# Seven products instead of plain ones for four pairs of another block of the second MLP, with the weight sums made beside the attention

**Trace summary.** How to read it: one execution, slowest core, us unless ns; L and a number is a source line. 1 busy time by engine, 2 the same in 40 slices (tenths; PEclk the granted TensorE clock), 3 DMA queues, 4 the chain that set the end, 5 groups by cost and what they waited for, 6 DMA issues and landing times.

```text
span 979.5 us, 15849 instructions
## 1 busy us (share of the span) xinstructions
PE 972.3 (99%) x5726; PEld 935.7 (96%) x5726; DVE 645.2 (66%) x1049; ACT 436.8 (45%) x747; POOL 714.8 (73%) x717
## 2 busy tenths in 40 slices
PE   8999999999999999999999999999999999999998
PEld 8999999899999999999999999999899999999998
DVE  6888888965445587765884555555555555567665
ACT  6777777885546354453444722333222213031210
POOL 5965555699998796995869998999933662586531
DMA  7354443616769777556755546786977777497631
GB/s 213 96 145 139 140 139 116 244 65 251 271 227 357 309 272 294 223 194 270 289 207 183 201 161 259 279 302 234 378 299 266 278 283 257 166 382 281 224 118 65
DMA packets 53134, 222.34 MB, mean 227 GB/s; under 512 B 22977, under 2 KB 25537, under 8 KB 38209
## 3 DMA queue, kind: packets, MB, share of 16 engines
q1 hardware_dynamic: 52832, 221.10, 62.4%
q10 hardware_dynamic: 224, 0.23, 0.1%
HBM read 154.73 MB, written 66.58 MB: 226 GB/s over the span
## 4 chain that ended last, share of the span: by engine, by line
PE 96%; DVE 3%; issue 0%; DVEq 0%
PE ab_ps L1011 20%; PE y_ps L1061 14%; PE d_ps L1011 12%; PE y_ps L1065 10%; PE b_ps L1011 7%; PE y_ps L1036 7%; PE num_ps L926 6%; PE proj_ps L826 5%; PE kv_ps L847 5%; PE a_ps L1011 5%; PE b_ps L1036 2%; PE q_tr_ps L908 2%; PE a_ps L1036 1%; PE kv_ps L841 1%; DVE row_max L1375 1%; DVE den L1391 1%
## 5 line engine op out<-in xcount | busy, mean ns | idle before, releaser
L1011 PE MATMUL ab_ps<-x_ops,up_w 128*128 128x384 f32 x1140 | 216.4, 335 | 1.1 <-DVE hid L1506 0.6
L1011 PEld LDWEIGHTS ab_ps<-x_ops,up_w 128*128 128x128 f32 x1140 | 199.6, 188 | 2.6 <-DVE hid L1506 0.9
L479 POOL TENSOR_TENSOR g_split<-hid,g_split 128x384 fp32r<-128x384 f32 x112 | 110.7, 1021 | 79.1 <-ACT g_split L1284 59.7
L1550 DVE TENSOR_TENSOR x<-y_ps,x 128x384 f32<-128x384 f32 (+1 forms) x180 | 107.8, 601 | 86.7 <-PE y_ps L1061 56.9
L1011 PE MATMUL d_ps<-x_ops,up_w 128*128 128x384 f32 x720 | 144.1, 334 | 0.0
L1061 PE MATMUL y_ps<-g_split,dn_w 128*128 128x384 f32 x768 | 135.1, 334 | 0.0
L1061 PEld LDWEIGHTS y_ps<-g_split,dn_w 128*128 128x128 f32 x768 | 133.3, 188 | 0.0
L1011 PEld LDWEIGHTS d_ps<-x_ops,up_w 128*128 128x128 f32 x720 | 126.5, 188 | 0.0
L1506 DVE TENSOR_TENSOR hid<-ab_ps,hid 128x384 f32<-128x384 f32 x114 | 63.5, 557 | 76.3 <-PE ab_ps L1011 76.1
L1065 PE MATMUL y_ps<-dn_w,g_split 128*128 128x512 f32 x432 | 100.0, 390 | 0.0
L1506 DVE TENSOR_TENSOR hid<-d_ps,hid 128x384 f32<-128x384 f32 x120 | 66.9, 557 | 48.4 <-PE d_ps L1011 48.1
(11 more groups left out here) (117 smaller groups left out, 1784.7 us busy)
## 6 DMA issues: line engine op xcount, KB each, us to landing
up_w<-up_kept SPq DMA_DIRECT2D x40, 1792.0 KB, 8.0
up_kept<-up_w SPq DMA_DIRECT2D x20, 1792.0 KB, 8.6
dn_w<-dn_kept SPq DMA_DIRECT2D x28, 1024.0 KB, 5.0
dn_kept<-dn_w SPq DMA_DIRECT2D x14, 1024.0 KB, 6.6
dn_w<-sum_kept SPq DMA_DIRECT2D x14, 1024.0 KB, 7.3
d_raw<-w_out SPq DMA_DIRECT2D x24, 512.0 KB, 5.6
sum_kept<-x SPq DMA_DIRECT2D x12, 512.0 KB, 3.6
q_in<-q_t SPq DMA_DIRECT2D x8, 576.0 KB, 4.0
```

What stands on the lines that cost most here:

```text
L479: nc.gpsimd.tensor_tensor(g_split[:, q % 2, 1, at, :], hid[:, u % 3, at, :], g_split[:, q % 2, 0, at, :].bitcast(F32), ALU.subtract).then_ ...
L1011: mm = nc.tensor.matmul(bank[side(u)], up_w[u % 3][:, wp, a, k * P:(k + 1) * P], x_ops[:, i, xp, k, :], start=i < 3 and k == 0 and m == 0, ...
L1550: nc.vector.tensor_tensor(to, of, to, ALU.add).then_inc(y_summed, 1)
```

**Old kernel.**

- time, median of 3 runs: 981.89 us (981.68 to 982.23)
- the profiled execution: 981.35 us, of which the span is 979.5 us
- PE busy: 972.3 us, 99% of the span
- DVE, ACT, POOL busy: 645.2, 436.8, 714.8 us
- granted TensorE clock: 1.00
- down products, first kind, plain: `y_ps` L1061 (8 results of 384 columns): 768 matmuls
- down products, second kind, plain: `y_ps` L1065 (6 results of 512 columns): 432 matmuls
- down products by seven: L1036: 588 matmuls (378 + 126 + 84, by the tile written)
- chain that ended last: PE 96%, DVE 3%

**Task.**

```python
def _attn_ref(q, k, v, w_phi):          # q, k, v: (4, 8, 576, 64), w_phi: (64, 128)
    def phi(x):
        proj = np.einsum('bhsd,df->bhsf', x, w_phi)
        proj = proj - np.max(np.abs(proj), axis=-1, keepdims=True)
        return np.concatenate([np.exp(proj), np.exp(-proj)], axis=-1)
    q_p, k_p = (phi(q), phi(k))
    kv = np.einsum('bhsf,bhsd->bhfd', k_p, v)
    z = np.sum(k_p, axis=2)
    num = np.einsum('bhsf,bhfd->bhsd', q_p, kv)
    den = np.einsum('bhsf,bhf->bhs', q_p, z)[..., None] + 1e-06
    return (num / den).astype(np.float32)

def _moe_ref(x, w_in, w_out):           # x: (2304, 512), w_in: (512, 2048), w_out: (2048, 512)
    r = np.maximum(x @ w_in, 0.0)
    return ((r * r) @ w_out).astype(np.float32)

def _moe2_ref(x, w_gate, w_val, w_out): # w_gate, w_val: (512, 1536), w_out: (1536, 512)
    gate = 1.0 / (1.0 + np.exp(-(x @ w_gate)))
    return (gate * (x @ w_val) @ w_out).astype(np.float32)
```

**Patch.**

- `SEVENS` becomes `(0, 6, 4, 0, 4, 4)`: the first four pairs of block 4 take `down_seven`. The two pairs left in that block take the plain product with eight results of 384 columns (weights stationary), where all six had taken the one with six results of 512 columns; block 4's output is then stored turned, and the host turns it back.
- The four weight sums of the second MLP move from block 4 to the attention. Attention units 1 to 4 now carry two sums each, units 5 and 6 one. The first three of the second MLP have their top part and their rest made one unit later. The tops are on DVE, which replaces ACT there.
- In the pair after the last seven pair, POOL takes the two gating multiplications from DVE. The differences of the next block's inputs are made by POOL in that pair, if the block had seven pairs.
- DVE's last hidden sum of a pair of the second MLP moves, in the second pair of a block, from behind the second combination to behind the fourth.

```diff
...
@@ -59,10 +58,10 @@
     YN = 2 * KC
     ON = TB // P
     OPS = 7
-    SEVENS = (0, 6, 4, 0, 0, 4)
+    SEVENS = (0, 6, 4, 0, 4, 4)
     SUMMED = max(SEVENS[:NB])
     SUMMED2 = SEVENS[-1]
-    TURNED = 2 * NB - 1
+    SUMS = SUMMED + SUMMED2
     assert 2 * D == P and DF == P and TILES == 9 and KC == 4 and DM == 512 and NB * TB == TOKENS
 
     up_kept = nc.dram_tensor("up_kept", [PREP_UP, P, 2 * OPS * 256], F32, kind="Internal").ap()
...
@@ -167,9 +165,8 @@
         def sums_of(k):
 
 
-            if k < SUMMED:
-                return t_sums, t_tops
-            return (a_raw[:, i].rearrange("p (a b) c -> p a (b c)", a=2) for i in range(2))
+            t = (BATCHES - 1 - waits_a_unit(k)) * SEQ
+            return x[:, 0:2, t:t + DM], x[:, 2:4, t:t + DM]
 
         def op_source(q, i):
 
...
@@ -290,17 +293,34 @@
 
         def results(q):
 
-            return YN if q < Q2 or block_of(q)[0] == TURNED else ON
+            return YN if q < Q2 or SEVENS[block_of(q)[0]] else ON
 
         def turned(q):
             return results(q) == YN
 
-        def summed_beside(n):
-
-
-            q = pair_of(n) - Q2 - (NB - 2) * PAIRS[1]
-            k = {0: 0, **{j + 1: j for j in range(1, SUMMED2)}}.get(q) if n >= U2 else None
-            return None if k is None else SUMMED + k
+        def sums_beside(u):
+
+
+            if not 1 <= u <= SUMMED:
+                return ()
+            return (2 * u - 2, 2 * u - 1) if u <= SUMMED2 else (SUMMED2 + u - 1,)
+
+        def summed(k):
+
+            return (k % 2, k // 2) if k < 2 * SUMMED2 else (0, k - SUMMED2)
+
+        def waits_a_unit(k):
+
+
+            mlp, pair = summed(k)
+            return mlp == 1 and pair < SUMMED2 - 1
+
+        def stored_ahead(k):
+
+            mlp, pair = summed(k)
+            if mlp == 1:
+                return (1, 32 * pair) if waits_a_unit(k) else (0, 32 * SUMMED2)
+            return (0, 32 * pair) if pair < SUMMED2 else (1, 32 * SUMMED2) if pair == SUMMED2 else (0, 32 * pair)
 
         def block_of(q):
 
@@ -324,6 +344,8 @@
 
             if blk == 0:
                 return range(4) if p == 5 else ()
+            if blk >= NB and SEVENS[blk]:
+                return ()
             at = p - PAIRS[blk // NB] + (4 if blk == NB else 5)
             return range(2 * at, 2 * at + 2) if 0 <= at < 2 else ()
 
...
@@ -409,24 +429,32 @@
                 nc.gpsimd.tensor_tensor(s4, a12, s2, ALU.subtract).then_inc(t_set, 1)
 
             def weight_sums_rest(k):
-                pool.wait_ge(t_hi, k + 1)
+                mlp, pair = summed(k)
+                pool.wait_ge(t_hi[mlp], pair + 1)
                 sums, tops = sums_of(k)
                 for i in range(2):
                     r = nc.gpsimd.tensor_tensor(sums[:, i, :].bitcast(F32R), sums[:, i, :], tops[:, i, :],
                                                 ALU.subtract)
-                r.then_inc(t_lo, 1)
+                r.then_inc(t_lo[mlp], 1)
 
             def unit(u, nxt, late):
                 nxt(True, 0)
                 nxt(True, 1)
-                if 1 <= u <= SUMMED:
-                    weight_sums(u - 1)
+                for k in sums_beside(u)[:1]:
+                    weight_sums(k)
                 late(0)
                 nxt(True, 2)
                 nxt(False, 0)
-                if 1 <= u <= SUMMED:
-                    weight_sums_rest(u - 1)
+                for k in sums_beside(u)[:1]:
+                    weight_sums_rest(k)
+                for k in sums_beside(u - 1)[1:]:
+                    if waits_a_unit(k):
+                        weight_sums_rest(k)
                 nxt(False, 1)
+                for k in sums_beside(u)[1:]:
+                    weight_sums(k)
+                    if not waits_a_unit(k):
+                        weight_sums_rest(k)
                 late(1)
                 nxt(False, 2)
 
@@ -524,6 +552,8 @@
                 t = blk % NB
                 if i == 0:
                     pool.wait_ge(x_lo, OPS * blk)
+                    if blk > NB and SEVENS[blk - 1]:
+                        pool.wait_ge(op_lo, OPS * sevens(Q2 + PAIRS[1] * (blk - NB)))
                     if blk >= NB:
                         pool.wait_ge(y_summed, y_before(PAIRS[0] * (t + 1)))
                 for k in range(2):
...
@@ -589,15 +619,10 @@
                     if ends:
                         for i in range(early):
                             x_rest(blk + 1, i)
-                    k = summed_beside(n)
-                    if k is not None and n == units_of(q)[0]:
-                        weight_sums(k)
-                    elif k is not None:
-                        weight_sums_rest(k)
+                    if gates_by_pool(q) and n == units_of(q)[-1]:
+                        gate(n, 0)
+                        gate(n, 1)
                     if seven(q) and n == units_of(q)[-1]:
-                        if q >= Q2:
-                            gate(n, 0)
-                            gate(n, 1)
                         for i in range(3):
                             hidden_sum(q, i)
                         for i in range(OPS):
@@ -605,6 +630,9 @@
                     elif n == units_of(q)[-1]:
                         for j in range(4):
                             g_rest(q, j)
+                    if blk >= NB and blk + 1 < 2 * NB and SEVENS[blk] == p > 0 and n == units_of(q)[-1]:
+                        for i in range(4):
+                            differ(blk + 1, i)
                     if ends:
                         for i in range(early, OPS):
                             x_rest(blk + 1, i)
...
@@ -748,9 +775,19 @@
                 for s in range(2):
                     sp.wait_ge(k_lo, CUTS * (2 * b + s + 2))
                     load_k(2 * b + s + 2)
-                    if 1 <= 2 * b + s < SUMMED:
-                        keep_sums(2 * b + s - 1)
-                        load_for_sums(2 * b + s)
+                    mine = sums_beside(2 * b + s)
+                    for k in mine[1:]:
+                        load_for_sums(k)
+                    for k in mine[:1]:
+                        keep_sums(k)
+                    for k in sums_beside(2 * b + s - 1)[1:]:
+                        if waits_a_unit(k):
+                            keep_sums(k)
+                    for k in mine[-1:]:
+                        load_for_sums(k + 1)
+                    for k in mine[1:]:
+                        if not waits_a_unit(k):
+                            keep_sums(k)
                     sp.wait_ge(q_lo, CUTS * (2 * b + s + 2))
                     load_q(2 * b + s + 2)
                     sp.wait_ge(kv_done, 2 * (2 * b + s) + 2)
...
@@ -1405,15 +1430,21 @@
                 late(0, 2)
                 shift(u, 3, False)
                 shift(u, 4, False)
-                if 1 <= u <= SUMMED:
-                    weight_sums_top(u - 1)
+                for k in sums_beside(u)[:1]:
+                    weight_sums_top(k)
                 nxt(0)
+                for k in sums_beside(u - 1)[1:]:
+                    if waits_a_unit(k):
+                        weight_sums_top(k)
                 nxt(1)
                 late(1, 0)
                 late(1, 1)
                 nxt(2)
                 nxt(3)
                 nxt(4)
+                for k in sums_beside(u)[1:]:
+                    if not waits_a_unit(k):
+                        weight_sums_top(k)
                 late(1, 2)
 
             def first_blocks_top(u):
@@ -1554,7 +1585,7 @@
                 at = (slice(1, 3), slice(3, 4))[j]
                 dve.wait_ge(sig_set, (u - U2) // 2 + 1)
                 dve.wait_ge(sum_set, 5 * u + 4 + j)
-                if seven(pair_of(u) - 1):
+                if gates_by_pool(pair_of(u) - 1):
                     dve.wait_ge(gated_set, 2 * (pair_of(u) - Q2) + j)
                 nc.vector.tensor_tensor(hid[:, u % 3, at, :], hid[:, u % 3, at, :], hid[:, (u - 1) % 3, at, :],
                                         ALU.mult).then_inc(gated_set, 1)
@@ -1574,7 +1605,7 @@
                     copy_first(n)
                     for i in range(5):
                         combine(n, i)
-                        if i == (3 if p == 1 and q < Q2 else 1) and first and seven(q - 1):
+                        if i == (3 if p == 1 else 1) and first and seven(q - 1):
                             last_hidden_sum(q - 1)
                         if i == 1 and n < 2:
                             invert(UNITS - 1, n, 2 - 2 * n)
@@ -1582,7 +1613,7 @@
                             invert(UNITS - 1, 1, 1)
                         if q >= Q2 and not first and i == 2:
                             gate_first(n)
-                        if q >= Q2 and not first and i >= 3 and not seven(q):
+                        if q >= Q2 and not first and i >= 3 and not gates_by_pool(q):
                             gate(n, i - 3)
                 else:
                     count = 2 * OPS if seven(q) else results(q)
...
```

(48 more changed lines are left out.)

**Outcome.** Run time stayed within half a per cent, down by 0.41%.

The changed kernel takes 978.15 us (median of 6 runs, 976.98 to 978.52) against 981.78 us for the kernel before (6 runs): 3.63 us less, a ratio of 0.9959 with a 95% interval of 0.9948 to 0.9970. The profiled execution took 978.22 us with a span of 976.4 us, against 981.35 and 979.5 us. The granted TensorE clock is 1.00 in all runs compared here but two of the 19 timings of the kernel before that stand beside the first four experiments (990.4 and 990.5 us at 0.997); without these two its median there is 982.16 us instead of 982.43.

What follows compares the result with a forecast made beforehand. The prediction took TensorE to bound the kernel where the change acts, and summed 981.9 - 3.4 - 1.0 + 0.8 = 978.3 us, with a range of 976.8 to 981.0 us.

Steps and rivals of the forecast that it cites:

- The main cause: Block 4: four pairs by seven products save 4 x 0.92 us, two plain pairs give 0.2 back; 3.4 us less.
- The two small hand-overs: Blocks 4 and 5: later hidden sum and gating on POOL shrink two small stalls; 1.0 us less for both.
- The price in the attention: Attention units 1 to 4: second weight sums cost 0.8 us, an estimate; the fourth unit can hold DVE, then TensorE.
- its pause of 6.04 us: Attention: POOL needs 2.9 us for a second sum and has 6.04 us idle there.
- way to a slower kernel: Attention units 2 to 4: second sum waits for weights or store; with block 4's stall 984.5 us; slower, chance 0.07.
- late q and k splits: Attention units 2 to 4: GpSimd passes its pause, and these splits stop TensorE for 1.5 us or more in each.
- Block 4's crowded pair: Block 4: some 8 us of POOL's input differences fall into one pair; POOL just keeps up, nothing added.

Runs made afterwards that it cites:

- the first four experiments: The kernel before with only the hand-overs; the changed kernel with block 4 plain, hidden sum put back, or fourth sum left out: 981.07, 981.79, 978.94, 977.15 us.

**Why the prediction was right.**

**The main cause.** The kernel became faster because TensorE, which runs back to back in blocks 4 and 5, has less to do in block 4: four down products by seven take 7.28 us each instead of 8.20. With everything changed but those products, block 4 took 136.68 us, as before (136.67), and the kernel 981.79 us, where the kernel before took 982.43 us in the same job; with them block 4 takes 133.17 us and the kernel 978.15 us against 981.78. 3.50 us is this; the two hand-overs give 1.40 us more and the moved sums cost 0.80 us. Forecast were 4 x 0.92 us, less 0.2 us because the two plain pairs that are left take a dearer form: 3.4 us.

**The two small hand-overs.** Right in kind, under-counted in size. Forecast was 1.0 us for moving DVE's last hidden sum behind two more combinations and for giving the gating of the pair behind the sevens to GpSimd; the kernel before with these two edits alone lost the 1.4 us of stalls in block 5 (116.52 us instead of 117.90) and took 981.07 against 982.43 us in the same job (982.16 us without its two outliers at 990 us). I held 0.4 us back because I expected block 4 to take over some of the same stalls. It did not: with the edits in place neither block stalls. They matter twice. With the hidden sum put back each of the two blocks became 0.89 us longer, with the gating put back 0.50 and 0.49 us. Without both edits, by adding these, block 4 would have gained only 3.5 - 1.4 = 2.1 us.

**The price in the attention.** Forecast were 0.8 us for all the sums, with unit 4 as the place that can hold DVE and then TensorE. The profiled execution shows 0.80 us, all in unit 4, and the chain of waits runs there from GpSimd's second sum over DVE's cast and its delayed row maxima to TensorE. With the fourth extra sum left out the loss is 0.03 us and the kernel took 977.15 us. That the number fits so well is luck: it was an estimate without a sum behind it, and four profiled executions with the same attention code lost 0.19, 0.80, 0.88 and 0.93 us. A fifth, with only the store split, lost 1.43 us. And the reason was only half seen. I set GpSimd's 2.9 us for a second sum against its pause of 6.04 us. In unit 3 what fills the pause is mostly not work but a wait: the second sum reuses the place of an earlier one and waits 4.9 us until that one is stored. It ended so late that the division after it began at 109.01 us, 2.4 us behind its old time with the later start allowed for (105.70 + 0.87). TensorE lost nothing in unit 3, but the lateness went into unit 4, which needs sum, cast and rests in one stretch and waits another 0.88 us for a store. Where the sum of unit 3 started 1.0 us sooner, the loss in unit 4 was 0.19 us instead of 0.80.

The wait for the store is the one that the prediction named in its way to a slower kernel. It happened, but not with that price: 0.8 us in one unit instead of 1.5 us in each of three, and through DVE's cast and not through late q and k splits. The 984.5 us of that way are also not fully accounted for: 978.3 + 3 x 1.5 is 982.8, and the stall that makes up the rest was given no size.

**Block 4's crowded pair.** Forecast was that GpSimd just keeps up with gating, differences and sums in one pair. It does: block 4's 133.17 us are 0.05 above the bare sum of its matmuls (133.12), and at 825.36 us GpSimd, after that pair's work, has waited 2.0 us for ScalarE before the next pair's rests.

**What was not forecast.** The profiled execution of the changed kernel starts 0.87 us later than the one before, and loses 0.10 us between the attention and block 4. The code up to the start is the same, and six further kernels that share it started 0.27 to 0.79 us later than the one before, one of them with an unchanged attention (0.46 us). So the start moves between executions. But all seven started later than the one profile of the kernel before, which alone can't show that the change has no part in it. A forecast from one profile carries this uncertainty.

**How close is luck.** With the measured terms the sum would have been 981.78 - 3.50 - 1.40 + 0.80 = 977.7 us. The 0.4 us that the hand-overs gave beyond the forecast and the 0.5 us from there to the measured 978.15, which fit the later start but aren't shown to be it, cancel. That is why 978.3 us came so close.

**What to carry to other kernels.**

Where TensorE runs back to back, price a change by start-to-start distances of whole products in the chain of waits; that gave 3.4 of 3.5 us. A pause of a helper engine is not free time until every wait of the new work is known, above all the store of what stood in the buffer; and lateness that costs nothing in one unit can be paid in the next. And look for the short stalls at the hand-overs of a stage before copying it to another block: here they would have taken back 1.4 of 3.5 us.

**What the runs showed of the hardware.**

TensorE's distance from matmul to matmul at a granted clock of 1.00 (2.4 GHz) is 8.20/36 = 0.228 us for 512 columns and 8.32/48 = 0.173 us for 384. The Trainium skill, in "TensorE: Matmul & The Clock Gate", section "Wait — 56ns, not 53.3ns?", gives the columns divided by 2.4 GHz plus about 2.5 ns, which would be 0.216 and 0.163 us by estimate. These float32r matmuls, each with a weight load of its own, do not agree: they take some 14 and 13 ns above the columns' time. The measured distances carried the forecast.

DVE's cast of 128x1024 values took 1.46 us in the kernel before while GpSimd was at work, and 0.69 us at 130.12 us in the changed kernel, while GpSimd waited for it. The time of the last hidden sum went with which of the two engines began first. In the kernel before it began at 861.70 us, just behind a GpSimd instruction (861.62, 1.02 us), and took 1.36 us. In the changed kernel it began at 861.72 us, just ahead of one, and took 0.56 us; GpSimd's took 1.33 us where its neighbours took 1.02:

```profile
861.82 1.33 POOL L539 TENSOR_TENSOR g_ops<-x_diff,g_ops 128x384 fp32r<-128x384 f32 x1
```

The Trainium skill, in "GPSIMD Engine Reference", section "Specifications", says that GpSimd's interfaces to the on-chip memory are shared with VectorE. The traces agree.

The first weighing matmuls began between 25.92 and 26.79 us over eight profiled executions with the same code up to there. In the latest of them the first six projection matmuls stood in the chain with 1.29 us, in the earliest with 0.73:

```profile
6.16 1.29 PE proj_ps L858 x6
```

A weight sum is stored by two DMAs of 512 KB each. In four executions with the same attention code the second sum of unit 3, which the landing of such a store released, began 78.35, 79.35, 79.45 and 79.49 us after the first weighing matmuls.
